# Five PSUM banks in place of four for the outputs of the down-projection

### Which function is being tuned?

```python
def _moe2_ref(x, w_gate, w1, w2):
    logits = x @ w_gate
    P = np.exp(logits - logits.max())
    for _ in range(8):
        P /= P.sum(1, keepdims=True) + 1e-09
        P /= P.sum(0, keepdims=True) + 1e-09
        P *= N / E
    out = np.zeros((N, D), dtype=np.float32)
    for e in range(E):
        h = np.maximum(x @ w1[e], 0.0)
        out += P[:, e:e + 1] * (h @ w2[e])
    return out
```

### Which lines change?

`down2` writes the six outputs of a unit into banks of the four 3 to 6, the start shifting by two from unit to unit, and output `i` waits until four outputs back has been taken. In the kernel after, this stays for the first expert (`routed=True`); from the second expert on, outputs 0 to 4 go into banks 3 to 7 and output 5 into bank 3 again. Output 0 waits until all six outputs of the unit before are taken, output 5 until output 0 of its own unit is; outputs 1 to 4 have no wait. `add_out` on VectorE reads from the same banks.

```diff
+        def out_bank(par, i, routed):
+
+            return OUT_BANK + ((2 * par + i) % 4 if routed else i % (OUTS - 1))
...
-            def down2(k, m, par, slot):
+            def down2(k, m, par, slot, routed=False):
 
                 pe.wait_ge(h_ready, 4 * k + 4)
                 pe.wait_ge(w2_ready, m + 1)
                 for i in range(OUTS):
-                    if not (isinstance(k, int) and k == 0 and i < 4):
-                        pe.wait_ge(o_free, OUTS * k + i - 3)
+                    if routed:
+                        if k or i >= 4:
+                            pe.wait_ge(o_free, OUTS * k + i - 3)
+                    elif i in (0, OUTS - 1):
+                        pe.wait_ge(o_free, OUTS * k + (i + 1) // OUTS)
                     side, cols = i // 3, slice(i % 3 * P, (i % 3 + 1) * P)
-                    split_products(ps[:, OUT_BANK + (2 * par + i) % 4, :],
+                    split_products(ps[:, out_bank(par, i, routed), :],
...
-                    down2(k, n, p, n % 2)
+                    down2(k, n, p, n % 2, routed=True)
...
-            def add_out(k, par, pair, e, how):
+            def add_out(k, par, pair, e, how, routed=False):
 
                 for i in range(OUTS):
                     dve.wait_ge(o_ready, OUTS * k + i + 1)
-                    o, y = out_tile(OUTS * (pair % 2) + i), ps[:, OUT_BANK + (2 * par + i) % 4, :]
+                    o, y = out_tile(OUTS * (pair % 2) + i), ps[:, out_bank(par, i, routed), :]
...
-                    add_out(k, p, p, 0, COPY if n == 0 else WEIGH if n == FPE - 1 else ADD)
+                    add_out(k, p, p, 0, COPY if n == 0 else WEIGH if n == FPE - 1 else ADD, routed=True)
```

### What did one profiled run look like?

The page is one execution under the profiler, slowest core; times in us unless marked ns, Lnnn a source line. Parts: engine busy times, 40 slices in busy tenths (PEclk is TensorE's granted clock), DMA queues, the critical chain, the costliest instruction groups (busy, mean ns, idle before and its releaser), DMA issues.

```text
span 2186.1 us, 35161 instructions
## 1 busy us (share of the span) xinstructions
PE 2121.7 (97%) x12100; PEld 1930.9 (88%) x12100; DVE 1418.8 (65%) x2620; ACT 643.7 (29%) x1439; POOL 498.5 (23%) x445
## 2 busy tenths in 40 slices
PE   9999999999999899999999999999997999999999
PEld 8889999999988788888988888888886888888888
DVE  7897554554768766666666666666666666666666
ACT  7752222122332222222222222222232323323332
POOL 6631000000220111111111111111123343343432
PEclk9999999999999999999999999999998999999999
DMA  6400100000000010110011011101103121121121
GB/s 185 130 34 20 38 29 0 29 19 10 0 20 29 30 39 19 38 38 34 23 38 38 19 38 38 38 19 38 39 24 112 58 73 61 58 77 58 64 70 58
DMA packets 69871, 97.62 MB, mean 45 GB/s; under 512 B 4544, under 2 KB 43456, under 8 KB 69824
## 3 DMA queue, kind: packets, MB, share of 16 engines
q1 hardware_dynamic: 69824, 97.03, 13.7%
HBM read 92.29 MB, written 4.72 MB: 44 GB/s over the span
## 4 chain that ended last, share of the span: by engine, by line
PE 71%; DVE 16%; issue 6%; ACT 6%; DVEq 1%; ACTq 0%; DMA 0%; SPq 0%
PE ps L616 14%; PE ps L618 13%; PE ps L617 13%; PE ps L692 9%; PE ps L694 9%; PE ps L693 9%; DVE w_lo L1246 3%; ACT w_hi L909 3%; DVE acc L1300 2%; DVE h_lo L1259 2%; DVE p_c L1266 2%; DVE x L1253 1%; PE ps L539 1%; ACT w_hi L905 1%; PE ps L573 1%
## 5 line engine op out<-in xcount | busy, mean ns | idle before, releaser
L616 PE MATMUL ps<-w_hi,h_hi 128*128 128x512 f32 x1152 | 458.7, 398 | 44.1 <-DVE acc L1300 38.7
L692 PE MATMUL ps<-x,w_hi 128*128 128x384 f32 x1344 | 453.2, 337 | 4.1 <-DVE u_c L1266 4.1
L1300 DVE SCALAR_TENSOR_TENSOR acc<-ps,prob,acc 128x512 f32<-128x512 f32 x534 | 378.6, 747 | 121.1 <-PE ps L618 121.0
L618 PE MATMUL ps<-w_hi,h_lo 128*128 128x512 f32 x1152 | 452.9, 393 | 0.0
L694 PE MATMUL ps<-x,w_lo 128*128 128x384 f32 x1344 | 452.4, 337 | 0.0
L617 PE MATMUL ps<-w_lo,h_hi 128*128 128x512 f32 x1152 | 452.1, 392 | 0.0
L693 PE MATMUL ps<-x,w_hi 128*128 128x384 f32 x1344 | 451.7, 336 | 0.0
L616 PEld LDWEIGHTS ps<-w_hi,h_hi 128*128 128x128 f32 x1152 | 217.3, 189 | 113.1 <-DVE acc L1300 64.1
L466 POOL TENSOR_TENSOR w_lo<-w_raw,w_hi 128x1024 fp32r<-128x1024 f32 x64 | 185.4, 2897 | 547.9 <-ACT w_hi L917 547.9
L692 PEld LDWEIGHTS ps<-x,w_hi 128*128 128x128 f32 x1344 | 253.8, 189 | 10.7 <-DVE u_c L1266 5.1
L452 POOL TENSOR_TENSOR w_sum<-w_raw 128x256 f32<-128x256 f32 x64 | 48.5, 758 | 930.7 <-DMA w_raw<-w 930.7
(11 more groups left out here) (130 smaller groups left out, 2995.4 us busy)
## 6 DMA issues: line engine op xcount, KB each, us to landing
w_raw<-w SPq DMA_DIRECT2D x128, 512.0 KB, 3.5
v_t<-v_win SPq DMA_DIRECT2D x16, 384.0 KB, 4.7
k_t<-kT SPq DMA_DIRECT2D x16, 288.0 KB, 3.1
q_pad<-qT SPq DMA_DIRECT2D x32, 144.0 KB, 4.3
result<-acc SPq DMA_DIRECT2D x5, 768.0 KB, 3.6
w_raw<-w_gate SPq DMA_DIRECT2D x6, 512.0 KB, 3.8
w_raw<-w_val SPq DMA_DIRECT2D x6, 512.0 KB, 4.8
w_raw<-w_out SPq DMA_DIRECT2D x6, 512.0 KB, 5.7
```

Of the source, the lines that this page charges most:

```text
L616: nc.tensor.matmul(dst, wh, xh, start=(m == 0), stop=False)
L618: last = nc.tensor.matmul(dst, wl, xh, start=False, stop=(m == n - 1))
L692: nc.tensor.matmul(dst, hi, x_hi, start=(opens and c == 0), stop=False, skip_group_check=True)
L1300: nc.vector.scalar_tensor_tensor(out=o, in0=y, scalar=weight, in1=o, op0=ALU.mult, op1=ALU.add).then_inc(o_free, 1)
```

### How long did it take before?

| | before |
|---|---|
| median of 3 runs | 2188.95 us (2188.53 to 2190.07) |
| profiled execution, its own time | 2187.94 us |
| its span | 2186.1 us |
| TensorE matmuls busy | 2121.7 us (97%) |
| TensorE weight loads busy | 1930.9 us (88%) |
| VectorE busy | 1418.8 us (65%) |
| ScalarE busy | 643.7 us (29%) |
| GpSimd busy | 498.5 us (23%) |
| mean granted TensorE clock | 0.993 of full |

### What was expected?

TensorE was taken to set the pace, standing at down-projection outputs until VectorE frees a bank. Gains of 36 us from 57 waits and 1.4 at the long one, less 1.2, made 36 us: 2153 us, range 2147 to 2164.

### Did it help?

The edit saved 1.8% of the run time.

| | before | after |
|---|---|---|
| median | 2188.74 us (2187.23 to 2190.07, 4 runs) | 2149.85 us (2149.48 to 2151.10, 4 runs) |
| ratio of after to before, 95% interval | | 0.9824 (0.9806 to 0.9841) |
| profiled execution, its own time / its span | 2187.94 / 2186.1 us | 2151.10 / 2149.3 us |
| matmuls busy | 2121.7 us (97%) | 2107.4 us (98%) |
| weight loads busy | 1930.9 us (88%) | 1939.2 us (90%) |

The account below looks back on a forecast made before the run.

Parts of the forecast that it names:

- What bounds the kernel: Down-projection after the first expert: TensorE sets the pace, waiting for VectorE to free a bank 58 times, 34.3 us.
- The size of one wait: At output 4, between matmul starts: 1.09 us shrink to 0.45, some 0.63 us gained per ordinary wait.
- The number of these waits, 57: Down-projection outputs after the first expert: 57 waits, the 58 listed without the 12.0 us one, make 36 us.
- That a wait shorter than one output vanishes: Only output 5 needs output 0 gone, one output (1.36 us) later, so an ordinary wait, being shorter, vanishes.
- The long wait: The 12.0 us wait for a late VectorE: one more output gets in ahead of it, for 1.4 us.
- The price: Between the last two units, output 0 must wait for the previous unit's last output: 1.2 us lost, once.
- The strongest way to a slower kernel: Output 0's new wait binding in all 88 units after the first expert, 1.2 us each: 106 us, giving 2259 us.
- No new wait elsewhere: VectorE has gaps ahead of the up-projection's sums, and weight splits follow TensorE's progress: no new wait handing back the gain.

### Why was the prediction right?

The forecast was 2153 us, with 2147 to 2164 as its range; 2149.85 us was measured against 2188.74 us before, ratio 0.9824 (0.9806 to 0.9841).

**What bounds the kernel.** The forecast said that TensorE sets the pace and stands, once for every weight split on VectorE, at output 4 of a down-projection (the fifth of a unit's six) until VectorE has taken output 0 and freed its bank. It does, and the end of these waits is the main cause of the gain. With five banks they are gone: a unit with a split takes 15.53 us in place of 16.2, 0.67 us less, in 57 units, which makes 38.0 us where the medians differ by 38.9. Two runs hold it to this cause. With the change's thinned-out waits and fixed order kept but only four banks, the kernel took 2186.56 us, ratio 1.000 (0.999 to 1.0011), and TensorE's waits were back, 58 with 34.0 us in all (58 with 34.3 us in the kernel before). With the four banks and the six waits of the kernel before, and VectorE merely taking output 0 ahead of the split (its making of the low halves of the next weights), it took 2146.40 us, ratio 0.9819 (0.9799 to 0.9838).

The Trainium skill's page "Perfetto Trace Analysis" says under Optimization Strategy that a gap which repeats on the engine that should be saturated can mean too little PSUM for the next tile. The trace agrees on its face: 58 gaps listed for one line, and a fifth bank closes 56 of them. But here the shortage was one of timing as well, since four banks were enough once VectorE took output 0 earlier.

**The size of one wait.** The forecast did not take the 0.36 us of idle time that the matmul's row shows, but the distance between starts, and had 0.63 us per wait. It measured 0.67: this term was too small, by 2 us over 57 units. The rows miss nothing large at the wait itself; behind it ten steps from start to start in the kernel before, 1511.79 to 1514.10, take 2.31 us, and the same ten in the kernel after, 1467.43 to 1469.70, take 2.27 us, which is the missing 0.04 us. Why matmuls run that little slower just behind a wait, with VectorE working its backlog off at the same time, was not tried. Had the sum been made from the idle time of the matmul rows, 34.3 us less the 10.7 us that stay of the long wait, it would have come to some 24 us.

The number of these waits, 57, came out by luck. The forecast took it as the 58 listed less the long one, but one of those 57 is the wait of the unit behind the long one, 1.8 us and not ordinary, while one ordinary wait is listed under another line of the kernel.

**That a wait shorter than one output vanishes.** It does, and the margin is a real one. In the kernel before TensorE goes on 0.80 us after VectorE starts on output 0 (1510.65 and 1511.45). In the kernel after that would be 1467.73, for a start at 1466.93, while output 5 starts at 1468.57: 0.84 us to spare. With one more VectorE instruction behind each weight split, 1.13 us by the starts, that was overdrawn, and 0.42 us came back in each unit with a split: the kernel took 2172.00 us, ratio 0.993 (0.9912 to 0.9948).

**The long wait.** TensorE waits longest where the third pair of tiles begins, as VectorE is late there. The forecast said that one more output gets in ahead of it, for 1.4 us; its unit became 1.29 us shorter, with the wait 12.04 us before and 10.68 us after. The unit behind it, which the forecast had among the ordinary ones, gained 1.36 us too, twice the forecast, its wait going from 1.8 to 0.5 us. At the long wait the granted clock is at its lower level for some time once TensorE goes on: in the six microseconds behind this wait it reads 0.50, so 1.2 GHz, before as well as after. These are the rows of that stretch, before and then after (the clock is the third number from the end):

```profile
1649.90:1655.90 6.00, 5.97 (x15) 4.81 (x16) 3.14 (x5) 0.00 (x0) 0.00 (x0) 0.50 0.35 131
```

```profile
1634.50:1640.50 6.00, 5.94 (x17) 5.36 (x18) 3.39 (x6) 0.49 (x1) 0.00 (x0) 0.50 0.57 214
```

The page "TensorE: Matmul & The Clock Gate" of the Trainium skill says in "What's actually happening" that idleness halves the clock until activity brings it back; the traces agree, with 0.50 behind 12.0 us of idleness and behind 10.7. Where VectorE takes output 0 ahead of the split, with four banks, the same stretch behind a wait of 10.7 us reads 0.72, and the unit takes 28.04 us against 29.29 with five banks. How much of this unit's time hangs on the clock was not tried.

**The price.** The forecast said that output 0 would now have to wait until all six outputs of the unit before are taken, that the up-projection in between hides this everywhere but at the last two units, and that it costs 1.2 us there. The end of the kernel, from VectorE's first sum of the last up-projection on, grew from 24.7 to 25.9 us, by 1.2 us, and the new wait is listed there with 0.9 us. The strongest way to a slower kernel, this wait in all 88 units after the first expert, is ruled out: TensorE's list of waits is empty between 780 and 1600 us, and behind 1680 us it holds only that one.

**No new wait elsewhere.** VectorE's gaps ahead of the up-projection's sums remain (1.24 to 1.35 us ahead of the first), and units without a weight split take the same 15.5 us before and after.

### What carries over to other kernels?

Where two engines run in program order and one of them has a block of other work once per unit, compare how late that block makes it with the other engine's step, to see how many buffers are needed: here one more bank put the need for the oldest buffer off by a step of 1.36 us, against a delay of 0.52 us, and 0.84 us were left over. Look at the order of the delaying engine too: taking the oldest buffer ahead of the block gave the same gain, within the intervals, with no buffer added. And take what a TensorE wait costs from the distance between matmul starts, not from the idle time of the matmul rows. The idle time of the weight loads shows the waits that the matmul rows hide, but overstates their cost here: 0.79 us for 0.67, and 0.55 for 0.42.

### What did the runs show of the hardware?

- A short wait of TensorE can be missing from the matmul rows altogether. With VectorE delayed by one more instruction, the matmul rows list 14.3 us in 3 waits, the weight loads 45.0 us in 58. A matmul's record lasts 0.39 us while starts are 0.23 us apart, so the record of the one at 1474.78 ends at 1475.17. The next starts at 1475.30 with no idle time listed, though 0.29 us are lost at this step. Of an ordinary wait of the kernel before the matmul row shows 0.36 us, and this is the row of its weight load:

```profile
1511.45 0.19 PEld L616 LDWEIGHTS ps<-w_hi,h_hi 128*128 128x128 f32 x1 [0.79 <-DVE acc L1300]
```

The Trainium skill's "Perfetto Trace Analysis" says in "Tensor Engine Instruction (MATMUL, LD_WEIGHTS)" that the end of a TensorE instruction is estimated, not observed, which fits.

- Starting again costs more than the wait: behind an ordinary wait the first matmul is followed by the next at 0.34 us in place of 0.23, and at 0.31 behind the one between the last two units.
- Three semaphore waits in a unit, in place of six, gave nothing that can be measured where four banks stayed (ratio 1.000, 0.999 to 1.0011), with the waits for register values inside the loops among them.
